# An up product's high-part passes in four blocks of 96 tokens in place of two units of 192

### Which function is being tuned?

```python
x = attention(q, k, v)                 # 1152 x 512
r = np.maximum(x @ w_in, 0.0)          # w_in 512 x 2048
x = (s * (r * r) + b) @ w_out          # w_out 2048 x 512
p = probs / (probs.sum(-1, keepdims=True) + 1e-09)
for e in range(4):                     # w1[e] 512 x 1024, w2[e] 1024 x 512
    h = np.maximum(x @ w1[e], 0.0)
    out += p[:, e:e + 1] * (h @ w2[e])
```

### What was edited?

Step 0's passes with x's high parts run over four blocks of 96 tokens, each behind its own `x_hi` count, where they ran over two units of 192. Each weight slice, high and low, is thus loaded once for each block: 32 loads and matmuls of 96 columns in place of 16 of 192. The passes with the low parts keep their form and order. `start` is still set on the first matmul alone.

```diff
                 if n == 0:
-                    units = [(h[:, 2 * u:2 * u + 2, :], (2 * u, 2)) for u in range(2)]
-                    for u, (out, part) in enumerate(units):
-                        e.wait_ge(x_hi, 2 * u + 2)
+                    for b in range(blocks[1]):
+                        e.wait_ge(x_hi, b + 1)
                         for k in range(KB):
                             for j, a in enumerate((w_hi[i], w_lo[i])):
-                                e.matmul(out, a[:, fb, P * k:P * (k + 1)], x_blocks(HI, k, part), start=(u == 0 and k == 0 and j == 0),
-                                         stop=False, skip_group_check=True)
-                    for u, (out, part) in enumerate(units):
+                                e.matmul(h[:, b:b + 1, :], a[:, fb, P * k:P * (k + 1)], x_blocks(HI, k, (b, 1)),
+                                         start=(b == 0 and k == 0 and j == 0), stop=False, skip_group_check=True)
+                    for u in range(2):
                         e.wait_ge(x_lo, 2 * u + 2)
                         for k in range(KB):
-                            mm = e.matmul(out, w_hi[i][:, fb, P * k:P * (k + 1)], x_blocks(LO, k, part), start=False,
-                                          stop=(u == 1 and k == KB - 1), skip_group_check=True)
+                            mm = e.matmul(h[:, 2 * u:2 * u + 2, :], w_hi[i][:, fb, P * k:P * (k + 1)], x_blocks(LO, k, (2 * u, 2)),
+                                          start=False, stop=(u == 1 and k == KB - 1), skip_group_check=True)
```

### What does the profiler show before the change?

How to read it: one execution, slowest core, us unless ns; L and a number is a source line. 1 busy time by engine, 2 the same in 40 slices (tenths; PEclk the granted TensorE clock), 3 DMA queues, 4 the chain that set the end, 5 groups by cost and what they waited for, 6 DMA issues and landing times.

```text
span 627.1 us, 11294 instructions
## 1 busy us (share of the span) xinstructions
PE 614.7 (98%) x4753; PEld 572.8 (91%) x4753; DVE 282.8 (45%) x485; ACT 235.3 (38%) x442; POOL 243.6 (39%) x210
## 2 busy tenths in 40 slices
PE   4999999999999999999999999999999999999997
PEld 3799999999999999999888999888999888999886
DVE  7655653535344322746332445332445332445332
ACT  4866553333333424544420344420344421344220
POOL 5585560010013316786620286610386610384000
PEclk9999999999999999999999999999999999999999
DMA  8394300110000004010000310100310001310111
GB/s 345 138 420 165 111 34 20 33 37 1 2 0 1 1 33 169 34 68 1 33 1 11 157 68 2 35 0 21 149 68 2 33 1 27 141 34 2 51 51 50
DMA packets 9314, 40.02 MB, mean 64 GB/s; under 512 B 1184, under 2 KB 1312, under 8 KB 7712
## 3 DMA queue, kind: packets, MB, share of 16 engines
q1 hardware_dynamic: 9120, 39.19, 17.2%
q10 hardware_dynamic: 144, 0.12, 0.1%
HBM read 36.95 MB, written 2.36 MB: 63 GB/s over the span
## 4 chain that ended last, share of the span: by engine, by line
PE 95%; DVE 2%; ACT 1%; DMA 1%; issue 0%; POOL 0%; SPq 0%; ACTq 0%
PE banks L810 31%; PE banks L733 28%; PE banks L700 15%; PE banks L720 15%; PE banks L600 1%; PE banks L664 1%; PE banks L652 1%; PE banks L614 1%; DMA q_in<-q_dram 1%; PE banks L630 1%; PE banks L689 0%; PE banks L623 0%; DVE a_pool L1189 0%; DVE stat_loc L1165 0%; POOL w_lo L1470 0%
## 5 line engine op out<-in xcount | busy, mean ns | idle before, releaser
L733 PE MATMUL banks<-t_form,a_form 128*128 128x288 f32 x768 | 117.7, 295 | 0.0
L810 PE MATMUL banks<-w_hi,eg_hi 128*128 128x512 f32 x288 | 112.1, 389 | 0.0
L810 PE MATMUL banks<-w_hi,eg_lo 128*128 128x512 f32 x288 | 112.1, 389 | 0.0
L810 PE MATMUL banks<-w_lo,eg_hi 128*128 128x512 f32 x288 | 112.0, 389 | 0.0
L733 PEld LDWEIGHTS banks<-t_form,a_form 128*128 128x128 f32 x768 | 107.3, 188 | 0.0
L700 PE MATMUL banks<-x,w_hi 128*128 128x384 f32 x376 | 98.1, 342 | 0.2 <-DVE g_lo L1317 0.2
L733 PE MATMUL banks<-b_form,a_form 128*128 128x288 f32 x576 | 92.0, 295 | 0.0
L1040 ACT ACTIVATE eg_hi<-h 128x1024 fp32r<-128x1024 f32 x36 | 38.2, 1061 | 118.8 <-PE banks L810 118.8
L733 PEld LDWEIGHTS banks<-b_form,a_form 128*128 128x128 f32 x576 | 81.9, 188 | 0.2
L700 PEld LDWEIGHTS banks<-x,w_hi 128*128 128x128 f32 x376 | 67.3, 188 | 1.6 <-issue 0.9
L1315 DVE SCALAR_TENSOR_TENSOR banks<-g_full,consts,banks 128x384 f32<-128x384 f32 x48 | 29.8, 622 | 76.5 <-ACT g_full L1079 76.2
(11 more groups left out here) (115 smaller groups left out, 838.3 us busy)
## 6 DMA issues: line engine op xcount, KB each, us to landing
a_raw<-w_dram SPq DMA_DIRECT2D x16, 512.0 KB, 3.2
w_lo_full<-w_dram SPq DMA_DIRECT2D x4, 2048.0 KB, 8.2
v_buf<-vwin_dram SPq DMA_DIRECT2D x6, 512.0 KB, 8.0
w_raw<-w_in_dram SPq DMA_DIRECT2D x3, 1024.0 KB
w_raw<-w_out_dram SPq DMA_DIRECT2D x3, 1024.0 KB
q_in<-q_dram SPq DMA_DIRECT2D x6, 384.0 KB, 5.6
out_dram<-acc SPq DMA_DIRECT2D x6, 256.0 KB, 2.0
v_tok<-vtok_dram SPq DMA_DIRECT2D x1, 1280.0 KB, 8.4
```

Source lines behind the costliest of these rows:

```text
L733: mm = e.matmul(bank_of(u, which), w, m, start=start and k == 0 and j == 0, stop=k == KB // 2 - 1 and j == 2, skip_group_check=True)
L810: mm = e.matmul(bank, a[:, f, :], w[:, f, :], start=(f == 0 and j == 0), stop=(f == E_BLOCKS - 1 and j == 2))
```

### How fast was the old version?

| what | value |
|---|---|
| time, median of 3 runs | 629.84 us |
| the profiled execution's own time | 629.27 us |
| its span in the trace | 627.1 us |
| TensorE matmuls (PE) busy | 614.7 us, 98% |
| TensorE weight loads (PEld) busy | 572.8 us, 91% |
| VectorE (DVE) / ScalarE (ACT) / GpSimd (POOL) busy | 282.8 / 235.3 / 243.6 us |
| share of TensorE in the chain that ended last | 95% |
| granted clock of the core, mean | 1.0 |

### What happened to the run time?

About level: a run takes 0.25% more time than it did.

The changed kernel took 630.98 us, the median of 13 runs (629.80 to 633.46). The kernel before, timed with it, took 629.47 us (13 runs, 628.56 to 630.08; its median in the first three runs had been 629.84). The ratio is 1.0025, with an interval of 1.0018 to 1.0032: the change cost 0.0025 x 629.47 = 1.6 us, with an interval of 1.1 to 2.0 us. The page moves little: the span goes from 627.1 to 628.6 us, matmuls busy from 614.7 to 616.7 us, weight loads from 572.8 to 575.0 us, and each has 4769 instructions instead of 4753. The loss is found in the stretch of step 0.

The account below looks back on a forecast made before the run. TensorE was taken to bound the kernel: 1.79 us of added loads less 0.33 and 0.10 us gave 1.36 us, about 1.2 us after possible smaller gains, added to 629.84 us for 631.0 us, range 630.4 to 631.5 us.

Parts of the forecast that it names:

- TensorE bounds the kernel: Around step 0: TensorE is busy 98% of the span, with few waits, so what is added moves everything behind it.
- The interval stays at 0.112 us: Step 0's high-part passes: the weight load is the floor, so matmul starts stay 0.112 us apart at 96 columns too.
- sixteen loads cost 1.79 us: Step 0's high-part passes: the sixteen extra matmuls, each with a weight load, cost 16 x 0.112 = 1.79 us.
- The case against it: High-part passes: interval follows columns, 0.056 us at 96; low parts start some 0.4 us earlier; 629.4 us; no separate chance given.
- The early start: First matmul of step 0: ScalarE's first block is ready before TensorE is free, so the start moves up 0.33 us.
- The wait between the two units: Step 0, 25.32 to 25.53 us: about 0.10 us of waiting for the second unit's blocks vanishes with more work ahead.
- The low parts: Step 0's low-part passes: their inputs will by then be long ready, which may give back 0.1 us.
- a later wait: A TensorE matmul wait after step 0's start, 0.2 us in all: may give back up to 0.2 us.
- The sum: Step 0's net loss: 1.79 - 0.33 - 0.10 = 1.36 us, about 1.2 us after possible gains from low parts and a later wait.

### Why was the prediction right?

The prediction was 631.0 us, in a range of 630.4 to 631.5 us; the median was 630.98 us. The direction was less sure: it gave 0.45 to slower by over 0.2%, 0.53 to no such change, and the kernel came out 0.25% slower (0.18 to 0.32%), on the side that it held slightly less likely, by a margin smaller than the interval.

That the time was met so closely is in part luck. The prediction added 1.2 us to 629.84 us, the median of the first three runs of the kernel before; over 13 runs that median is 629.47 us, 0.37 us lower, and the loss was 1.6 us, 0.4 us higher. The two cancel.

**The main cause of the loss is the 16 added weight loads, on an engine with only 0.2 us of waiting behind them to take them up.** TensorE starts a matmul only every 0.112 us when each has a load of 128x128 weights, whether it moves 192, 96 or 48 columns; so halving the columns and doubling the matmuls took the passes with x's high parts from 2.01 to 3.61 us. Two further kernels show that it is the load. With weights of 64 columns in place of 128 and the same 32 matmuls of 96, the interval fell to 0.058 us and the kernel took 629.70 us, no slower than the one before (ratio 1.0001, 0.9992 to 1.0010). With 32 loads and 192 columns each, the passes took 3.63 us, as with 96. The kernel with 64 weight columns also makes half of the output's rows, and no run parts the two. The Trainium skill, "TensorE: Matmul & The Clock Gate", section "LDWEIGHTS (loading the stationary operand)", says that a load's time goes with its columns, P / 1.2 ns; worked out from that, an estimate is 107 ns for 128 columns and 53 ns for 64. The traces agree within about 5 ns: 112 and 58 ns between starts.

Point by point:

- *TensorE bounds the kernel, so what step 0 gains or loses reaches the end.* Right. From the last local values of the prelude to the scores behind step 0 the trace shows 1.24 us more; the ten of 13 runs with a mean granted clock of 1.00 average 1.25 us more than the kernel before.
- *The interval stays at 0.112 us, sixteen loads cost 1.79 us.* Right. The trace has 3.61 us for 32 matmuls. The case against it, an interval that follows the columns, would have brought the kernel down to 629.4 us; with blocks of 48 tokens the interval at full clock was still 0.112 us.
- *The early start gives back 0.33 us.* Right, with 0.40 us: the first matmul started 1.48 us after the last local values of the prelude did, and now starts 1.08 us after. With the same blocks, but waits for whole units, it came 0.39 us later again, and a wait of 0.32 us was back. The finer waits themselves cost nothing.
- *The wait between the two units, 0.10 us, vanishes.* Right, but it was sized too small: 3.61 - 2.01 = 1.60 us is 1.79 less 0.19 us. Beside the step of 0.21 us between the units, the next one, from 25.53 to 25.72 us, was 0.08 us longer than 0.112 us too, and both are gone.
- *The low parts may give back 0.1 us, a later wait up to 0.2 us.* Both failed. The low-part passes took 1.03 us where they took 0.99 us, and the wait for g's low part is still 0.2 us. That wait follows work which moved along with TensorE: VectorE starts this low part at 30.96 us where it was 29.45 us, 1.51 us later, just as the scores behind step 0 do. So the wait could absorb nothing. The 1.2 us that the prediction was left with after these two terms is near the trace's 1.24 us only because the two gains above came out larger than forecast.
- *The sum has no term for the clock.* That failed, for some runs. Three of 13 runs had a mean granted clock of 0.995 to 0.997 and took 632.41 us on average, 1.7 us above the other ten; spread over all runs that is 3 x 1.73 / 13 = 0.4 us, which with the 1.25 us of the ten makes 1.65 us, beside the 1.6 us (1.1 to 2.0) of the ratio. The timeline of the kernel with the same 32 matmuls of 96 columns, but waits for whole units, shows what can happen: with no idle time since the passes began at 24.42 us, the clock fell to 0.50 at 27.3 us and came back only at 34 us, and the kernel took 633.23 us. With 192 columns to each of the same 32 loads, on another chip, all seven runs kept 0.999 or 1.00 and the median was 631.15 us. What decides whether the clock falls is not shown. That the three runs lost their clock in the same place is inferred: their timelines were not recorded.

What the range left out was thus the upper tail: of the 13 runs, 632.20 and 633.46 us lie well above 631.5 us. The median stays inside because such runs are few.

### What carries over to other kernels?

Where the weight load already sets the interval of starts, cutting matmuls into narrower ones to start sooner costs one more load per added piece, 0.112 us here. It pays only if the wait it removes is longer: here 0.40 + 0.19 us stood against 1.79 us of loads. Even with only the first unit cut, for 0.90 us of loads, the trace was 0.39 us behind. Compare the interval of starts at two widths first; where the narrower one does not come faster, as at 192 and 96 columns here, a further cut buys no speed. And look at the granted clock of each run when a stretch of narrow matmuls grows: a median can hide a tail.

### What did the hardware show that was not expected?

- TensorE lost its full clock without any idle time. With 48 columns per load of 128x128 the granted clock fell from 1.00 to 0.50 near 26.5 us, with a matmul at every moment since before the passes began at 23.50 us. With 96 columns and waits for whole units it fell at 27.3 us; there the passes began at 24.42 us, behind 0.32 us of waiting. From the start of the passes to the fall the matmuls' busy share was full in both, so a full row of matmuls was no sign that the clock would hold.
- At the lower clock (0.50) the interval of the same pair of load and matmul is 0.213 us where it is 0.112 us at 1.00 (48 columns), and the record of one load grows from 0.19 to 0.33 us: the load slows down too. The Trainium skill, "TensorE: Matmul & The Clock Gate", section "What's actually happening", has two states of the clock, 1.2 GHz and 2.4 GHz. The traces agree: the settled values are 0.50 and 1.00, and others, such as 0.67, stand only in stretches that hold a change.
- The times of a load of full size and of the columns moved do not add. At 192, 96 and 48 columns the interval was 0.112 us each time. In the kernel before, down products of 384 columns start (35.44 - 33.52) / 11 = 0.175 us apart, though each has a load of 128x128 as well:

```profile
33.52 0.34 PE L720 MATMUL banks<-g_hi,w_hi 128*128 128x384 f32 x1
...
35.44 0.33 PE L720 MATMUL banks<-g_hi,w_lo 128*128 128x384 f32 x1
```

- The kernel that moved fewer columns was slower. With half of the high-part columns left out and all loads kept it took 633.00 us, 2 us more than the changed kernel. In its trace the interval at full clock was the same 0.112 us, and the clock stood at 0.50 from near 26.7 to 33.5 us.
